# Cross term, new values, join and outputs of a delta-rule attention on four quarters of TensorE instead of two, with the turns of queries and keys at another place in the step

### What does this kernel compute?

```python
# q, k, v: (4, 8, 768, 48), beta: (4, 8, 768)
k_n = k / (np.linalg.norm(k, axis=-1, keepdims=True) + 1e-06)
state = np.zeros((B, H, D, D), dtype=np.float32)
for t in range(S):
    kt, vt, bt = (k_n[:, :, t], v[:, :, t], beta[:, :, t, None])
    y[:, :, t] = np.einsum('bhd,bhde->bhe', q[:, :, t], state)
    v_old = np.einsum('bhde,bhd->bhe', state, kt)
    state = state + bt[:, :, :, None] * np.einsum('bhd,bhe->bhde', kt, vt - v_old)
# then: x = y as (3072, 384); soft mixture of experts (8 experts, 4 slots each);
# h = x @ w_in;  out = np.maximum(0.01 * h, h) @ w_out
```

### What does the change do?

In the cross term and the join, the result of partitions 0 to 63 now goes to partitions 64 to 127 of PSUM, and the other way round; ScalarE's copies swap it back (the cross term's copy becomes two of 64 partitions each). The matmuls of the cross term are issued in turn with those of the new values, and those of the join in turn with those of the outputs y. The turned queries and keys of tile g+10 move from the end of the step to between u and the change of state, queries first. ScalarE's order becomes: u, the cross term, turned queries, turned keys, the join, y, the turned outputs, grams and scores. In the last step and in step 0 the parts that have no partner are issued alone.

```diff
-                last = nc.tensor.matmul(turned[0][half(c), h * C:(h + 1) * C], bridge[half(c), h].rearrange("p b c -> p (b c)"),
-                                        inv_t[t // GROUP % 2][half(c), h * GROUP + t % GROUP, :], start=True, stop=True)
+        def cross_of(t, h, c):
+            return nc.tensor.matmul(turned[0][half(1 - c), h * C:(h + 1) * C], bridge[half(c), h].rearrange("p b c -> p (b c)"),
+                                    inv_t[t // GROUP % 2][half(c), h * GROUP + t % GROUP, :], start=True, stop=True)
+
+        def wait_join(g, t):
             pe.wait_ge(cross_ready, t + 1)
             pe.wait_ge(first_ready, t + 1)
-            pe.wait_ge(qT_ready, done(g + LEAD + (1 if g >= 0 else 2)))
+            pe.wait_ge(qT_ready, done(g + LEAD + 2))
+
+        def join_of(h, c):
+            return nc.tensor.matmul(turned[1][half(1 - c), h * C:(h + 1) * C], first_half[half(c), h].rearrange("p b c -> p (b c)"),
+                                    cross[half(c), h // 2 * 2:h // 2 * 2 + 2, :].rearrange("p r c -> p (r c)"),
+                                    start=True, stop=True)
...
+        def cross_and_values(g, t):
+            wait_cross(g, t)
+            wait_values(g)
+            for h, c in both:
+                last_value, last_cross = value_of(g, h, c), cross_of(t, h, c)
+            last_value.then_inc(u_full, 1)
+            last_cross.then_inc(cross_full, 1)
...
+        def join_and_outputs(g, t):
+            wait_join(g, t)
+            pe.wait_ge(masked, g + 1)
+            for h, c in both:
+                last_join, last_output = join_of(h, c), output_of(g, h, c)
+            last_join.then_inc(join_full, 1)
+            last_output.then_inc(y_full, 1)
...
             if g >= 0:
-                pe.wait_ge(join_ready, done(g + 2))
+                pe.wait_ge(join_ready, done(g + 1))
...
                 old_values(g)
+                old_outputs(g)
             else:
                 new_values(g)
-            if g > 0:
-                old_outputs(g)
-            if (t := tile(g + 1)) is not None:
+            t = tile(g + 1)
+            if g == 0:
                 cross_terms(g, t)
-            if g > 0:
+                keep_warm()
+            elif t is not None:
+                cross_and_values(g, t)
+            else:
                 new_values(g)
-            else:
-                keep_warm()
-            if (t := tile(g + 1)) is not None:
-                join(g, t)
-            if g == 0:
-                keep_warm()
-            if g + 1 < NTILE:
+            if (ahead := tile(g + LEAD + 1)) is not None:
+                if g == 0:
+                    pe.wait_ge(pads_ready, 2)
+                turned_queries(g, ahead)
+                turned_keys(g, ahead)
+            if t is not None:
                 state_change(g)
+                join_and_outputs(g, t)
             else:
                 pe.wait_ge(u_ready, g + 1)
             if g > 0:
                 turned_outputs(g - 1)
-            outputs(g)
-            if (t := tile(g + LEAD + 1)) is not None:
-                turned_keys(g, t)
-                if g == 0:
-                    pe.wait_ge(pads_ready, 2)
-                turned_queries(g, t)
+            if t is None:
+                outputs(g)
             if (t := tile(g + LEAD)) is not None:
                 grams_and_scores(g, t)
...
-            nc.scalar.copy(cross[:], turned[0][:, 0:H * C].rearrange("p (h c) -> p h c", c=C)[:, :, HALF:]).then_inc(cross_ready, 1)
+            for c in range(2):
+                last = nc.scalar.copy(cross[half(c)], turned[0][half(1 - c), 0:H * C].rearrange("p (h c) -> p h c", c=C)[:, :, HALF:])
+            last.then_inc(cross_ready, 1)
...
-                                      turned[1][part(b), 0:H * C].rearrange("p (h x c) -> p h x c", x=4, c=HALF)[:, :, 0:4:3, :])
+                                      turned[1][part((b + 2) % B), 0:H * C].rearrange("p (h x c) -> p h x c", x=4, c=HALF)[:, :, 0:4:3, :])
...
-            if g == 0:
-                keep_values(g)
+            keep_values(g)
             if (t := tile(g + 1)) is not None:
                 keep_cross(t)
-            if g > 0:
-                keep_values(g)
-            if (t := tile(g + 1)) is not None:
+            if (ahead := tile(g + LEAD + 1)) is not None:
+                keep_q(ahead)
+                keep_k(ahead)
+            if t is not None:
                 keep_join(t)
             if (m := batch_at(g, UNPACK)) is not None:
                 square_roots(m)
-            if g > 0:
+            if t is None:
                 keep_turned(g - 1)
             act.wait_ge(y_full, g + 1)
             nc.scalar.copy(x_all[:, g, :], kept[:, 0:DM]).then_inc(x_ready, 1)
-            if (t := tile(g + LEAD + 1)) is not None:
-                keep_k(t)
-                keep_q(t)
+            if g > 0 and t is not None:
+                keep_turned(g - 1)
```

More of the change, by code:

```diff
@@ L406, in old_outputs, with wait_cross @@
                                  start=(p == 0), stop=False, skip_group_check=True)
-        def cross_terms(g, t):
+        def wait_cross(g, t):
             pe.wait_ge(blocks_ready, 4)
@@ L414, in cross_terms, with wait_values @@
             pe.wait_ge(kT_ready, done(g + LEAD + (1 if g >= 0 else 2)))
-            for h, c in both:
-                last = nc.tensor.matmul(turned[0][half(c), h * C:(h + 1) * C], bridge[half(c), h].rearrange("p b c -> p (b c)"),
-                                        inv_t[t // GROUP % 2][half(c), h * GROUP + t % GROUP, :], start=True, stop=True)
-            last.then_inc(cross_full, 1)
-        def join(g, t):
+        def cross_of(t, h, c):
+            return nc.tensor.matmul(turned[0][half(1 - c), h * C:(h + 1) * C], bridge[half(c), h].rearrange("p b c -> p (b c)"),
+                                    inv_t[t // GROUP % 2][half(c), h * GROUP + t % GROUP, :], start=True, stop=True)
+        def wait_join(g, t):
             pe.wait_ge(cross_ready, t + 1)
             pe.wait_ge(first_ready, t + 1)
-            pe.wait_ge(qT_ready, done(g + LEAD + (1 if g >= 0 else 2)))
[L424 to L430, removed]
+            pe.wait_ge(qT_ready, done(g + LEAD + 2))
[3 more added lines that the diff above has]
+                                    start=True, stop=True)
+        def wait_values(g):
             if g:
@@ L436, in new_values, with value_of, cross_terms, join @@
             pe.wait_ge(join_ready, g + 1)
+        def value_of(g, h, c):
             values = resid[g % 2] if g else v_raw[:, 0]
+            return nc.tensor.matmul(mixed[half(c), own_heads(h)], whole_t[g % 2][half(c), h].rearrange("p b c -> p (b c)"),
+                                    values[half(c), h, :], start=True, stop=True)
+        def cross_terms(g, t):
+            wait_cross(g, t)
             for h, c in both:
-                last = nc.tensor.matmul(mixed[half(c), own_heads(h)], whole_t[g % 2][half(c), h].rearrange("p b c -> p (b c)"),
-                                        values[half(c), h, :], start=True, stop=True)
-            last.then_inc(u_full, 1)
+                last = cross_of(t, h, c)
+            last.then_inc(cross_full, 1)
+        def join(g, t):
+            wait_join(g, t)
+            for h, c in both:
+                last = join_of(h, c)
+            last.then_inc(join_full, 1)
+        def new_values(g):
+            wait_values(g)
+            for h, c in both:
+                last = value_of(g, h, c)
+            last.then_inc(u_full, 1)
+        def cross_and_values(g, t):
+            wait_cross(g, t)
+            wait_values(g)
+            for h, c in both:
+                last_value, last_cross = value_of(g, h, c), cross_of(t, h, c)
+            last_value.then_inc(u_full, 1)
+            last_cross.then_inc(cross_full, 1)
         def state_change(g):
@@ L450, in state_change, with output_of @@
             last.then_inc(dS_full, 1)
+        def output_of(g, h, c):
+            return nc.tensor.matmul(kept[half(c), own_heads(h)], m_ring[half(c), mt(g), h, :], u[g % 2][half(c), h, :],
+                                    start=(g == 0 and h == 0), stop=True, skip_group_check=True)
         def outputs(g):
@@ L454, in outputs @@
             for h, c in both:
-                last = nc.tensor.matmul(kept[half(c), own_heads(h)], m_ring[half(c), mt(g), h, :], u[g % 2][half(c), h, :],
-                                        start=(g == 0 and h == 0), stop=True, skip_group_check=True)
+                last = output_of(g, h, c)
             last.then_inc(y_full, 1)
+        def join_and_outputs(g, t):
+            wait_join(g, t)
+            pe.wait_ge(masked, g + 1)
+            for h, c in both:
+                last_join, last_output = join_of(h, c), output_of(g, h, c)
+            last_join.then_inc(join_full, 1)
+            last_output.then_inc(y_full, 1)
         def logits(t):
```

### What did one profiled run look like?

The page is one execution under the profiler, slowest core; times in us unless marked ns, Lnnn a source line. Parts: engine busy times, 40 slices in busy tenths (PEclk is TensorE's granted clock), DMA queues, the critical chain, the costliest instruction groups (busy, mean ns, idle before and its releaser), DMA issues.

```text
span 563.1 us, 19681 instructions
## 1 busy us (share of the span) xinstructions
PE 533.0 (95%) x8287; PEld 465.2 (83%) x8287; DVE 333.2 (59%) x614; ACT 269.5 (48%) x588; POOL 138.4 (25%) x200
## 2 busy tenths in 40 slices
PE   7779999999999988998897889999999999999997
PEld 4567899999999988997334348999999999999997
DVE  3847758768667688433525258565565655655653
ACT  4862656566565533332212165454454544544542
POOL 9933353444444444450000034000000000000000
PEclk9965999999999999999889789999999999999999
DMA  9941333365331234567989800010010010100101
GB/s 144 167 78 30 62 65 73 54 140 106 65 70 33 70 92 111 175 223 250 377 273 378 300 0 1 0 58 0 0 56 0 14 42 0 56 0 0 56 1 56
DMA packets 91146, 51.74 MB, mean 92 GB/s; under 512 B 72480, under 2 KB 85952, under 8 KB 91072
## 3 DMA queue, kind: packets, MB, share of 16 engines
q1 hardware_dynamic: 87200, 48.47, 32.6%
q0 software_dynamic: 1152, 1.59, 1.5%
q10 hardware_dynamic: 2720, 0.59, 0.8%
HBM read 45.91 MB, written 4.72 MB: 90 GB/s over the span
## 4 chain that ended last, share of the span: by engine, by line
PE 84%; DVE 7%; ACT 3%; issue 2%; POOL 2%; DMA 1%; DVEq 0%; ACTq 0%; POOLq 0%
PE turned L1244 6%; PE turned L1245 6%; PE turned L1246 6%; PE turned L416 4%; PE deep L447 4%; PE kept L455 4%; PE mixed L439 4%; PE deep L1229 4%; PE turned L425 4%; PE turned L509 3%; PE deep L480 3%; PE mixed L462 3%; PE mixed L1245 3%; PE mixed L1244 3%; PE kept L1244 3%; PE kept L1245 3%
## 5 line engine op out<-in xcount | busy, mean ns | idle before, releaser
L1285 DVE TENSOR_TENSOR g_full<-leaked,deep 128x512 f32<-128x512 f32 x96 | 65.9, 687 | 88.8 <-ACT leaked L1261 88.3
L1261 ACT ACTIVATE leaked<-deep 128x512 f32<-128x512 f32 x96 | 57.4, 599 | 108.0 <-PE deep L1229 108.0
L1290 DVE TENSOR_TENSOR g_lo<-g_full,g_hi 128x512 fp32r<-128x512 f32 x96 | 68.7, 716 | 0.2
L796 DVE TENSOR_TENSOR state<-state,deep 64x768 f32<-64x768 f32 x46 | 43.7, 951 | 41.7 <-PE deep L447 41.0
L1244 PE MATMUL turned<-w_hi,g_hi 128*128 128x384 f32 x192 | 64.2, 334 | 0.4 <-DVE m_stack L1010 0.4
L1246 PE MATMUL turned<-w_hi,g_lo 128*128 128x384 f32 x192 | 64.1, 334 | 0.0
L1245 PE MATMUL turned<-w_lo,g_hi 128*128 128x384 f32 x192 | 64.1, 334 | 0.0
L1266 ACT CAST g_hi<-g_full 128x512 fp32r<-128x512 f32 x96 | 58.8, 612 | 1.2 <-DVE g_full L1285 1.2
L1229 PE MATMUL deep<-c_stack,m_stack 128*128 (+1 forms) x96 | 37.6, 395 | 2.2 <-DVE m_stack L1010 2.2
L339 POOL TENSOR_TENSOR bridge<-gram,constants 128x256 f32<-128x256 f32 x24 | 15.1, 629 | 95.5 <-PE turned L416 95.5
L1244 PEld LDWEIGHTS turned<-w_hi,g_hi 128*128 128x128 f32 x192 | 36.0, 188 | 0.7 <-issue 0.7
(11 more groups left out here) (163 smaller groups left out, 1090.6 us busy)
## 6 DMA issues: line engine op xcount, KB each, us to landing
w<-in_moe_w_dram SPq DMA_DIRECT2D x24, 512.0 KB, 4.6
w<-in_moe_w_dram SPq DMA_DIRECT2D x8, 1536.0 KB, 13.6
v_raw<-in_v_dram SPq DMA_DIRECT2D x96, 48.0 KB, 2.2
out_dram<-out_sb SPq DMA_DIRECT2D x24, 192.0 KB, 1.9
k_raw<-in_k_dram SPq DMA_DIRECT2D x88, 48.0 KB, 3.1
w_in_sb<-in_moe_w_in_dram SPq DMA_DIRECT2D x4, 768.0 KB, 13.4
w_out_sb<-in_moe_w_out_dram SPq DMA_DIRECT2D x4, 768.0 KB, 13.3
q_raw<-in_q_dram SPq DMA_DIRECT2D x56, 48.0 KB, 2.1
```

Of the source, the lines that this page charges most:

```text
L796: nc.vector.tensor_tensor(own, own, gain[:, :, :, par, :], ALU.add).then_inc(state_ready, 1)
L1261: nc.scalar.mul(leaked[k % 2][:], h_ps[k % SLOTS][:], LEAK).then_inc(scaled_done, 1)
L1285: nc.vector.tensor_tensor(g_full[k % 2][:], leaked[k % 2][:], h_ps[k % SLOTS][:], ALU.max).then_inc(max_done, 1)
L1290: nc.vector.tensor_tensor(g_lo[slot][:], g_full[(k - 1) % 2][:], g_hi[slot][:].bitcast(F32), ALU.subtract).then_inc(lo_done, 1)
```

### How fast was the old version?

| what | value |
|---|---|
| median of 3 runs | 565.2 us (562.15 to 570.37) |
| profiled execution, its own time | 564.88 us |
| span of the profile | 563.1 us |
| TensorE matmul busy | 533.0 us, 95% |
| TensorE weight load busy | 465.2 us, 83% |
| VectorE busy | 333.2 us, 59% |
| ScalarE busy | 269.5 us, 48% |
| GpSimd busy | 138.4 us, 25% |
| chain that ended last | PE 84%, DVE 7%, ACT 3% |
| mean granted TensorE clock | 0.96 |
| change of state (L447), first and last start | 50.9 us, 256.9 us |
| starts of the state update (L796) in three steps | 121.25, 130.97, 140.69 us |

### What was predicted before the run?

TensorE was taken to bound the kernel where the change acts; 6 us gained in 14 steps less 2 us lost in 9 later ones made 4 us less: 561 us, range 549 to 577.

### Did it help?

Change in run time: +2.8%.

| what | before | after |
|---|---|---|
| median | 566.09 us (4 runs) | 583.67 us (4 runs, 579.01 to 587.87) |
| ratio, 95% interval | | 1.0282, 1.0169 to 1.0394 |
| profiled execution, its own time | 564.88 us | 579.01 us |
| span of the profile | 563.1 us | 577.2 us |
| mean granted TensorE clock | 0.96 | 0.929 |

By the ratio the change makes the kernel 2.8% slower, between 1.7 and 3.9%. In the profiled executions the 22 steps between the first and the last state update grew by 19.9 us; the span grew by 14.1 us, since the part ahead of the steps got 2.3 us and the part behind them 3.4 us shorter.

The account below looks back on a forecast made before the run.

Parts of the forecast that it names:

- the four quarters: Cross, u, join and y: paired groups need about 1.2 us per 64 instructions, so 4.0 us become 2.4 in each step.
- new waits: Openings from the new order, before turned keys, residual and next old values; they give much of the 1.6 us back.
- a loss of the clock: No term in the prediction: its gains and waits carry no allowance for a lower TensorE clock.
- that for the residual: Before the new values: the cross term no longer hides the residual, 0.2 us in a step.
- a way to 585 us: Strongest way to slower: four quarters stay at 27 ns, 1.7 us a pair, same waits; slower by over 2% had 0.21.
- The turned keys wait: Turned keys wait for u's copy and two half copies of the cross term; 0.75 us left open.
- the change of state in later steps: In the 9 later steps, where nothing is turned, it waits 0.55 us for u's copy.
- the old values there: At the end of each of the 9 later steps the next old values wait 1.1 us.
- The first 14 steps: Faster quarters less the new waits gain about 0.45 us in each, 6 us together.

### Why was the prediction wrong?

It forecast 561 us, within 549 to 577, and no clear change: 1.6 us less per step by the four quarters, paid back for the most part by new waits. Measured were 583.67 us, by the ratio 2.8% more than before. The step that failed is that the sum takes gains and waits at full clock throughout: a loss of the clock it put at nothing, and gave no reason. Its second fault is one wait, that for the residual, which was mis-sized.

**The main cause is the clock, which the sum did not hold.** The 22 steps took 224.1 us instead of 204.3. From 60 to 270 us, 52 us ran at a granted clock of 0.50, which is 1.2 GHz (32 us in a second profiled execution), where the kernel before had 4 us. An ordinary step takes 9.15 to 9.49 us at 1.00 and 12.2 to 12.4 us where about half of it or more is at 0.50; a late one took 12.10 us at 0.50, where the kernel before took 7.66 us at 1.00. With a few matmuls that compute nothing put into the waits, short enough to hold nothing up (ordinary steps of 9.15 and 9.33 us are there as before), the mean granted clock went from 0.926 to 0.940 up to 0.963 to 0.972, and the time from 582.32 to 567.65 us beside the same runs of the kernel before (562.70 us). The runs of the changed kernel scatter (574.02 to 585.15 us); by the medians the half clock is 14.7 of the 19.6 us that the change costs, without its runs of 582.71 and 585.15 us 10.3 of 15.3 us.

**About 5 us are left with the filling in place.** In the trace of the filled kernel (a run of 561.22 us), which has no half clock from 60 to 270 us, the 22 steps take 207.0 us against 204.3, though the four products are shorter: waits and gaps are as long as what the four quarters save, and a little longer. So even at full clock the steps gave no gain, where 4 us were forecast. The other runs of the filled kernel have a lower clock (0.963 to 0.967), so part of the 5 us can still be the clock.

What TensorE did before a fall is seen in the changed kernel's trace (stretch, its length, then busy us of TensorE matmul and load, VectorE, ScalarE, GpSimd, and the granted clock, DMA share, GB/s):

```profile
84.00:86.00 2.00, 0.34 (x24) 0.37 (x25) 1.86 (x7) 0.08 (x1) 0.00 (x0) 1.00 0.27 47
86.00:88.00 2.00, 1.38 (x59) 1.11 (x52) 1.10 (x5) 1.10 (x4) 0.99 (x2) 0.92 0.30 56
88.00:90.00 2.00, 1.98 (x21) 1.67 (x24) 0.00 (x0) 1.07 (x2) 1.89 (x3) 0.50 0.00 0
...
126.00:128.00 2.00, 0.86 (x43) 0.65 (x32) 1.79 (x8) 1.28 (x3) 0.19 (x1) 1.00 0.56 101
128.00:130.00 2.00, 0.88 (x60) 0.91 (x62) 1.80 (x8) 0.00 (x0) 0.00 (x0) 1.00 0.30 51
```

TensorE stood for 2.0 us at 84 us and the clock fell at 88 us, for 10 us; it stood for 2.3 us at 127 us and the clock stayed whole for the next 13 us. No single wait decides: the changed kernel with only its residual waits filled (584.5 us), or with its waits for the cross term cut from 7.5 to 1.5 us, lost the clock again. Four quarters at once are not enough for a fall, since the filled kernels use them at 1.00. Nor were waits enough in the first 14 steps: the kernel before with two more waits of 0.4 to 0.6 us in a step kept 1.00 from its second to its 15th step, and the changed kernel with cross term and join back on their own two quarters, whose waits are nearly the same (the residual up to 1.4 us in place of 2.3), kept it from 52 to 222 us, in one run. Behind the first of these 14 steps the traces show a fall only in kernels with the short paired products: one or two in those whose waits behind u are open, one in the one with every wait filled, none in the two with the waits behind u filled and few or no matmuls ahead of the new values. With the turned queries and keys back in their old place the clock still fell (0.83 from 110 to 160 us in a run of 587.43 us), so their move is not needed. What exactly the clock follows stays open. The Trainium skill says in "TensorE: Matmul & The Clock Gate", Part 1: The HAM clock gate, that a gate gives the array one of two clocks according to how busy TensorE has lately been; this trace agrees on the two levels, 1.00 and 0.50.

**The four quarters did about what was forecast.** A pair of groups takes 1.1 us (forecast 1.2), 17 ns an instruction against 32 ns in two quarters. With only the swap of the halves undone the kernel took 606.8 us in one run and the ordinary step 10.83 us in place of about 9.3: they are worth 1.5 us a step (forecast 1.6). The prediction also named a way to 585 us, by quarters that run no faster than 27 ns an instruction; that it came near the measured time is luck, since its cause is wrong.

**The waits in an ordinary step were sized about right.** The turned keys wait 0.6 us (forecast 0.75), the change of state in later steps 0.6 us (0.55), the old values there up to 1.0 us (1.1). The first 14 steps were to gain 0.45 us each; the ordinary ones gained 0.2 to 0.6 us.

**The residual was the mis-sized term: 0.2 us forecast in a step, 0.3 to 0.5 us measured in ordinary ones and 1.4 to 2.3 us in three of the four with the square root, one step of four.** TensorE and VectorE in the step with the square root, in the changed kernel:

```profile
81.08 0.49 DVE L760 TENSOR_SCALAR small<-small 128x32 f32<-128x32 f32 x1 [0.50 <-ACT small L697]
...
83.97 0.68 DVE L783 TENSOR_TENSOR scaled<-lower,small 128x512 f32<-128x512 f32 x1
...
84.69 0.55 DVE L818 TENSOR_TENSOR resid<-v_raw,mixed 128x384 f32<-128x384 f32 x1
...
85.66 0.22 PE L442 MATMUL mixed<-resid,whole_t 64*64 64x48 f32 x1 [2.03 <-DVE resid L818]
```

VectorE takes 3.6 us for the norms (81.08 to 84.65 us) between the state update and the residual, and it starts them 0.5 us late because it waits for the square root, which ScalarE takes after the join's copies. In the kernel before the same chain followed the state update at once, and TensorE did not wait for the residual in the first 14 steps; now TensorE is there 2 us before the residual and stands. With the square root ahead of the join's copies, and the cross term copied ahead of u, VectorE's 0.5 us were gone, but these waits stayed at 1.3 to 2.2 us. Such a step is 10.5 to 11.4 us long at full clock instead of 9.72, which takes back most or all of what the three ordinary ones between gain: three of 9.3 and one of 10.5 or 11.4 us make 38.4 or 39.3 us, against 4 x 9.72 = 38.9 us.

**Gaps came that no forecast had.** Inside the paired groups TensorE sometimes stands though every semaphore has been passed; the loads in the changed kernel:

```profile
139.04 0.14 PEld L419 LDWEIGHTS turned<-inv_t,bridge 64*64 64x64 f32 x1
140.33 0.13 PEld L442 LDWEIGHTS mixed<-resid,whole_t 64*64 64x64 f32 x1 [1.16 <-issue]
```

Nine waits that end in nothing that the profile shows, most of them in these groups, make 5 us in this trace of the changed kernel from 50 to 280 us. They are absent with the same instructions in two quarters, at half the pace. Eight of the nine begin 1.3 to 2.3 us behind the start of a 16 KB transfer on a queue of kind "instruction" (here at 138.0 us), and such transfers come only every 5 us; but the two-quarter kernel has 43 such transfers in the same stretch and no gap. That the supply of instructions is the cause was not shown. The Trainium skill, "Runtime: NRT & Kernel Launch", Instruction fetch mechanics, says that engines are fed in blocks of 256 instructions and that this is mostly hidden; no run here decides whether it was hidden in these groups.

**Filling has a price of its own.** With every opened wait filled, the residual waits of ordinary steps among them, the clock stayed at 1.00 from 100 to 260 us and the kernel still took 588.4 us: filling stood on the path (in one step the new values began 0.9 us behind the residual in place of 0.4 us), and more of the unexplained gaps came (12.7 us in place of 5.2 and 8.9 us in two traces of the changed kernel).

### What carries over to other kernels?

When a change makes the bounding engine faster in a chain of small stages, write down for each stage what the others still need in the same step, and do it for the worst step of a cycle, not for the ordinary one: here a 3.6 us chain on VectorE, covered until then, came out in every fourth step. Where TensorE comes to stand in many small waits, write a second sum at half clock beside the one at full clock: it can lose the clock, and then whole steps run slower. Look at the granted clock in short stretches before judging the waits; steps of 12 us beside steps of 9 us in one loop are the sign.

### What did the runs show of the hardware that was not expected?

Two 64x64 groups issued in turn on four quarters need 1.1 us for 64 instructions, and 1.0 us each on two quarters, with 32 or 48 moving columns. A stop of TensorE of 2.0 us was followed, 2 us after its end, by 10 us at half clock in one place, and one of 2.3 us by 13 us at full clock in another. Matmuls without use, placed where TensorE waited anyway, made a kernel 10 to 15 us faster.
